# Two chunks of an up projection computed in turn, each into its own PSUM bank

## The diff under test

The function that computes one chunk takes a width. With a width of two it waits for both banks to be free and then issues each product for chunk f and then for chunk f+1, so that successive matmuls go to different banks. Each chunk is signalled after its own last product. The calls for the first two tiles of unit 0 keep a width of one; all later tiles use two.

```diff
-            def up_chunk(buf, i, j, f, chunk0):
+            def up_chunk(buf, i, j, f, chunk0, width=1):
 
                 cols = bass.ds((2 * i + j) * TOK, TOK)
-                fs = slice(f * PART, (f + 1) * PART)
-                pe.wait_ge(h_ok, chunk0 + f + 1)
+                pe.wait_ge(h_ok, chunk0 + f + width)
                 for c in range(KC):
                     for s, (w, x) in enumerate(((w1_hi, xT_hi), (w1_hi, xT_lo), (w1_lo, xT_hi))):
-                        last = nc.tensor.matmul(h_bank(f)[:, 0:TOK], w[:, buf, c, fs], x[:, c, cols],
-                                                start=(c == 0 and s == 0), stop=(c == KC - 1 and s == 2))
-                last.then_inc(up, 1)
+                        for g in range(f, f + width):
+                            last = nc.tensor.matmul(h_bank(g)[:, 0:TOK], w[:, buf, c, g * PART:(g + 1) * PART],
+                                                    x[:, c, cols],
+                                                    start=(c == 0 and s == 0), stop=(c == KC - 1 and s == 2))
+                            if c == KC - 1 and s == 2:
+                                last.then_inc(up, 1)
@@
                 for j in range(2):
-                    for f in range(FC):
-                        up_chunk(buf, i, j, f, (tile0 + j) * FC)
+                    for f in range(0, FC, 2):
+                        up_chunk(buf, i, j, f, (tile0 + j) * FC, 2)
```

## The program it belongs to

```python
# mixture of experts: N, D, E, F = 2304, 512, 8, 1024
for e in range(E):
    h = np.maximum(x @ w1[e], 0.0)
    ye = h @ w2[e]
    out += P[:, e:e + 1] * ye
...
# last network: n_tokens, d_model, d_ff = 2304, 512, 2048
h = x @ w_in
g = h * np.cos(h)
return (g @ w_out).astype(np.float32)
```

## The kernel as it stood

| what | value |
|---|---|
| median time | 2245.9 us |
| span of the profiled execution | 2241.2 us |
| TensorE busy, share of the span | 2175.9 us, 97% |
| chain of waits: line 517 / line 504 | 43% / 43% |
| TensorE waiting for `h_lo` (line 958) before an up matmul, 1860 to 2241 us | 2.5 us, 4 times |
| ScalarE Relu into `h_hi` (line 650), mean of one | 492 ns |
| VectorE `h_lo` of a routed chunk (line 897), mean of one | 557 ns |
| VectorE add of a row in the cosine units (line 886), mean of one | 689 ns |
| starts of line 517's matmuls, 2063.06 to 2069.86 us | 30 steps, 0.227 us each |
| granted TensorE clock, 300 to 2241 us | 1.00 of full speed |

### One profiled run, no edit

The page is one execution under the profiler, slowest core; times in us unless marked ns, Lnnn a source line. Parts: engine busy times, 40 slices in busy tenths (PEclk is TensorE's granted clock), DMA queues, the critical chain, the costliest instruction groups (busy, mean ns, idle before and its releaser), DMA issues.

```text
span 2241.2 us, 32211 instructions
## 1 busy us (share of the span) xinstructions
PE 2175.9 (97%) x11482; PEld 1978.9 (88%) x11482; DVE 858.9 (38%) x1706; ACT 510.8 (23%) x1240; POOL 395.4 (18%) x391
## 2 busy tenths in 40 slices
PE   7999779999999999999999999999999999999999
PEld 6878669989989989999998998999999898998998
DVE  5884232233222222222222222222222355655655
ACT  4664001111111101111110111110111134544544
POOL 5551202112020201202020211202021120202000
PEclk9999989999999999999999999999999999999999
DMA  6551001000010000001010100101010000000001
GB/s 146 151 134 49 19 19 38 3 35 21 16 37 0 38 0 37 19 19 37 0 37 0 37 19 19 37 0 37 0 37 5 33 20 19 21 17 19 0 28 56
DMA packets 27478, 70.78 MB, mean 32 GB/s; under 512 B 2608, under 2 KB 11824, under 8 KB 22320
## 3 DMA queue, kind: packets, MB, share of 16 engines
q1 hardware_dynamic: 27440, 70.28, 10.2%
HBM read 65.55 MB, written 4.72 MB: 31 GB/s over the span
## 4 chain that ended last, share of the span: by engine, by line
PE 91%; DVE 4%; issue 3%; DMA 1%; ACT 0%; SPq 0%; POOL 0%; DVEq 0%; POOLq 0%
PE bank L517 43%; PE bank L504 43%; PE bank L460 2%; DVE probs L738 1%; PE bank L426 1%; PE bank L440 1%; DVE den L751 1%; PE bank L472 1%; PE bank L427 0%; DVE h_lo L958 0%; DMA q_raw<-in_qT 0%; PE bank L526 0%; ACT h_hi L700 0%; DVE h_gate L972 0%; DMA k_raw<-in_kT 0%
## 5 line engine op out<-in xcount | busy, mean ns | idle before, releaser
L504 PE MATMUL bank<-xT_hi,w_hi 128*128 (+1 forms) x1920 | 643.2, 335 | 3.2 <-DVE h_lo L958 3.2
L504 PE MATMUL bank<-xT_hi,w_lo 128*128 (+1 forms) x1920 | 642.2, 334 | 0.0
L504 PE MATMUL bank<-xT_lo,w_hi 128*128 (+1 forms) x1920 | 641.8, 334 | 0.0
L517 PE MATMUL bank<-w_hi,h_hi 128*128 128x512 f32 x1440 | 562.9, 391 | 30.6 <-DVE y L884 30.6
L517 PE MATMUL bank<-w_hi,h_lo 128*128 128x512 f32 x1440 | 562.6, 391 | 0.0
L517 PE MATMUL bank<-w_lo,h_hi 128*128 128x512 f32 x1440 | 562.3, 390 | 0.0
L650 ACT ACTIVATE h_hi<-bank 128x384 fp32r<-128x384 f32 x384 | 188.9, 492 | 1391.3 <-PE bank L504 1391.3
L897 DVE SCALAR_TENSOR_TENSOR h_lo<-bank,h_hi 128x384 fp32r<-128x384 f32 x384 | 213.9, 557 | 575.0 <-ACT h_hi L650 574.6
L886 DVE SCALAR_TENSOR_TENSOR y<-bank,route,y 128x512 f32 (+1 forms) x252 | 189.1, 750 | 481.4 <-PE bank L517 481.4
L504 PEld LDWEIGHTS bank<-xT_hi,w_hi 128*128 128x128 f32 x1920 | 360.4, 188 | 7.5 <-DVE h_lo L958 3.4
L504 PEld LDWEIGHTS bank<-xT_lo,w_hi 128*128 128x128 f32 x1920 | 360.4, 188 | 2.2
(11 more groups left out here) (81 smaller groups left out, 1087.2 us busy)
## 6 DMA issues: line engine op xcount, KB each, us to landing
raw<-in_wA SPq DMA_DIRECT2D x20, 1024.0 KB, 4.7
raw<-in_wB SPq DMA_DIRECT2D x20, 1024.0 KB, 4.8
k_raw<-in_kT SPq DMA_DIRECT2D x32, 288.0 KB, 4.5
q_raw<-in_qT SPq DMA_DIRECT2D x32, 288.0 KB, 5.5
out<-y SPq DMA_DIRECT2D x18, 256.0 KB, 2.0
vv<-in_v SPq DMA_DIRECT2D x16, 256.0 KB, 2.6
vv<-in_v SPq DMA_DIRECT2D x16, 32.0 KB, 2.6
wg_raw<-in_wg SPq DMA_DIRECT2D x1, 16.0 KB, 5.2
```

The lines of the kernel that those rows point to most:

```text
L504: last = nc.tensor.matmul(h_bank(f)[:, 0:TOK], w[:, buf, c, fs], x[:, c, cols], start=(c == 0 and s == 0), stop=(c == KC - 1 and s == 2))
L517: last = nc.tensor.matmul(y_bank(n)[:, :], h[:, j, f, ns], w[:, buf, f, :], start=(f == 0 and s == 0), stop=(f == FC - 1 and s == 2))
```

## Forecast, written ahead of the run

TensorE, busy 97% of the span, was taken to bound the kernel. No gain from banks, 98 us of cosine waits and 12 us of later chain, with 2.5 us of waits already existing, made about 108 us more: 2353 us, 2322 to 2375.

## Measured

New time over old: 1.0793, so slower.

The changed kernel takes 2423.23 us (median of 4, 2417.2 to 2443.28) against 2248.35 us (median of 4, 2240.18 to 2268.89) for the kernel before: ratio 1.0793, 95% interval 1.0716 to 1.0871. The forecast was 2353 us, 2322 to 2375: slower as forecast, but by more than the range allowed. A ratio leaves out executions more than 1.5% above the fastest of their kernel and a median does not, so where many executions are long, as in the later runs of the kernel before, the two differ.

A forecast was written before the change was run, and what follows sets the result against it.

The forecast's parts named there:

- That alternating banks gains nothing: Up matmuls: starts stay 0.174 us apart, bank changes cost or save nothing visible, so no gain; faster by over 0.5%: 4%.
- That the cosine units stall: Last four units: TensorE waits for banks 0 and 1 until chunks 2 and 3 are computed, twice in each of 12 iterations.
- The length of one wait: Cosine units, before an up pair: 2.08, 0.58, 0.53, 0.6 and about 0.3 us make 4.1 us; 98 us in all.
- What a wait costs behind it: Cosine units, after a wait: about 0.3 us for semaphores and refill, no term for a slower clock.
- That the chain would also delay the down tiles, 12 us: Cosine units, behind the last pair: chain of 9.1 us against a down tile's 8.2, about 1 us per iteration, 12 us.
- That the attention would stay as it was: Attention, before the first up matmul: no term, so no change was counted there.
- the cosine term: Last four units: waits of 98 us and a later chain end of 12 us, about 108 us with existing waits of 2.5 us.

## Afterwards

### Why the prediction was right and wrong

**That alternating banks gains nothing: right.** The prediction read it from an unchanged step across a bank change. With the change, 46 up matmuls start in 8.00 us, 0.174 us each as before. With the change in the routed units alone those units took 1645.0 us against 1643.5, and with chunks computed one after the other there, 1644.9 us in another run. The Trainium skill ("TensorE: Matmul & The Clock Gate", "Wait — 56ns, not 53.3ns?") gives the step as the columns at 2.4 GHz and about 2.5 ns. By that 384 columns would take 162.5 ns, an estimate from that page; the trace has 174 ns with one bank and with two, and the measurement decides.

**That the cosine units stall: right, and this is the main cause.** ScalarE counts the turns of chunk k (the first step of the cosine) before it writes `h_hi` of chunk k-2, so the banks of chunks 0 and 1 come free only after chunks 2 and 3 are computed. The change computes these two in turn, so that both are ready only at the end. They arrive together right when TensorE wants the first two banks again, and it must wait for two steps of the chain. The trace has 24 such waits, 3.6 us on average, and the stretch of the cosine units grew from 402.9 to 533.8 us, 130.9 us. With the change in the cosine units alone the stretch was 536.3 us; with it in the routed units alone, 402.1 us.

**The length of one wait: right in size.** The prediction summed 4.1 us from the steps of the chain, 98 us in all; the trace shows gaps of 3.62 and 4.25 us in one iteration, and 87.5 us over 24 waits. The step from one turn count to the next took 1.77 us in the first of the two, instead of 2.08. With TensorE only waiting for both banks, but computing one chunk after the other, the waits were 2.0 us. So the late first chunk makes up nearly half of each wait.

**What a wait costs behind it: this is the step that failed in the changed code.** The prediction priced a wait as idle time alone, with 0.3 us for semaphores and refill. But TensorE's clock fell to half behind it: the first seven pairs took 4.10 instead of 2.43 us, 1.67 us lost per wait, about 40 us over 24. The test was to fill 18 of the waits with 22 unused matmuls each: the clock stayed at 1.00 behind all 18 and the stretch became 28.4 us shorter although 396 matmuls were added. The profile before the change could have warned: around its one long wait, of 30 us in the first routed unit, the granted clock had fallen to 0.50.

**That the chain would also delay the down tiles, 12 us: wrong in size.** The prediction compared 9.1 us of chain behind the last up matmuls with 8.2 us of one down tile, about 1 us of waiting in each iteration. The waits of down matmuls for a row's add came to 1.7 us in the cosine units. In the iteration of the timeline the chain took 8.5 us (2048.64 to 2057.17), and the wait was 0.16 us: a small error in a sum of 9 us was most of the difference that it was used for.

**That the attention would stay as it was: the step that failed by most.** The prediction had no term and no range for this stage, and gave no reason. Of the 182.5 us between the two profiled spans, 48.6 lie ahead of the first up matmul, in code that the change doesn't touch, at a granted clock of 0.73 instead of 0.99. The same changed kernel, profiled again, took 212.3 us there instead of 243.4. With the change confined to the routed units it took 261.1 us. Executions of the kernel before range over 2238 to 2331 us of span as well, the long ones at a lower mean clock (0.936 against 0.992); three more, of 2333 to 2337 us, had a mean clock of 0.993, and no trace shows why they were long. On a chip where both kernels ran more often, their medians are 137 us apart. So 131 us of the measured loss are caused by the change as shown, and 3 us at most lie in the routed units. The rest lies in the attention, whose length, as reckoned from the spans, scatters without the change too. Whether the change also makes a long attention likelier stays open: about a third of the kernel before's executions were short there (below 204 us), and none of 19 of the changed kernel and its variants.

In sum: the forecast of 2353 us was 70 us below the measured 2423. Of these, 23 us are the cosine term (108 forecast, 130.9 measured), 3 us the routed units, and about 44 us the attention; the cosine and routed units alone would have given some 2380 us, just outside the range, and the attention alone some 2397. That the cosine term missed by only 23 us was partly luck: the waits and the down tiles were put about 20 us too high, and the 40 us of slow clock behind the waits at nothing.

### What to carry to other kernels

Before batching two products that were computed one after the other, look at what frees their buffers: where the consumer is skewed by as many items as the producer now delivers at once, the two can wait for each other although the consuming engines are idle for much of the time. Price a wait on TensorE of some microseconds as the wait and the slow matmuls that can follow it. And compare kernels stretch by stretch, not only by the total: here a stretch that the change doesn't touch took 243 us in one profile of the changed kernel and 212 in another.

### What the runs showed of the hardware

Two things were not expected. In the changed kernel's cosine units all 24 waits, of 3.5 to 4.3 us, were followed by matmuls at the half clock. Where TensorE only waited for both banks, with waits of 1.6 to 3.4 us, the clock fell behind three of 24 (2.35, 2.77 and 3.37 us) and not behind another of 3.38 us, so the length of a wait alone doesn't tell whether the clock falls. And in the attention, where TensorE was busy 87% of the time with short gaps, the low clock can hold for more than 100 us: with the change in the routed units alone it stood at 0.50 from 100 us to the end of that stage.

```profile
80.00:100.00 20.00, 19.23 (x93) 17.62 (x93) 11.17 (x43) 10.08 (x36) 9.88 (x7) 0.53 0.42 105
100.00:120.00 20.00, 20.00 (x94) 17.91 (x93) 7.80 (x33) 8.87 (x32) 6.37 (x4) 0.50 0.59 162
...
240.00:260.00 20.00, 20.00 (x95) 18.07 (x95) 7.02 (x31) 8.83 (x32) 0.00 (x0) 0.50 0.00 1
```

From 100 to 120 us 94 matmuls run, where the kernel before ran 153 at a clock of 1.00 and was busy for 18.82 us; TensorE is then recorded as fully busy, and the clock is still not given back. So the busy share in the records doesn't tell how much TensorE is doing. Such phases also came and went within the attention: in the changed kernel's profile the clock was at 0.50 from about 81 to 101 us, at 1.00 again until 132, and then at 0.50 to the end; in that of the kernel before it was down for some 3 us, from 82 us, and came back. In all six profiles in which the attention ended at 0.50, the clock was back at 1.00 about 5 us after the first up matmul. What decides whether such a phase ends sooner is not shown.
